# Attention scores of level 2 in column tiles, the levels and the quads over more slots, and k's blocks issued by ScalarE

## The edit

Level 2 joins the levels whose scores are computed in column tiles (`TILED`). The later levels move: level 4 from slot 6 to 7, level 5 from 7 to 8, level 6 from 8 to 9. The fade of q becomes a step of its own (`q_fade`), placed apart from the level. The quads' cross products go one chunk at a time over slots 8 and 9. `y`, `update` and `x` of each chunk come one slot later, so that the last `x` lies in the last slot, 17; the fade of the state keeps its slot. In slots 8 and 9 GpSimd does the low part of g after its attention steps and not before them. The blocks of k for the next half are issued by ScalarE in slots 11 to 14, 4 DMAs per slot, and no longer by SyncE (except for the first such load). The pieces of the w_in and w_out weights change their order, and w_out's last rows come in slots 10 to 15; v is loaded after the quads of q and k.

```diff
--- before.py
+++ after.py
@@ -100,17 +100,14 @@
 
     low_by = ["pool"] * 7 + ["dve", "dve", "pool"] * 2
     rows_left = wout_pieces[OUT_ALONE:]
-    by_dve = {4: win_pieces[6:7], 5: win_pieces[7:8], 6: win_pieces[8:9], 8: win_pieces[9:10],
-              9: win_pieces[10:11] + rows_left[7:8], 10: win_pieces[11:12] + rows_left[8:9]}
-    by_pool = {0: rows_left[0:1], 4: rows_left[1:2], 5: rows_left[2:3], 6: rows_left[3:4], 8: rows_left[4:5],
-               9: rows_left[5:6], 10: rows_left[6:7]}
+    by_dve = {4: win_pieces[6:8], 5: win_pieces[8:9], 9: win_pieces[9:12]}
+    by_pool = {0: rows_left[0:1], 2: rows_left[1:2], 3: rows_left[2:3]} | {10 + i: rows_left[3 + i:4 + i] for i in range(6)}
     first_of_slot = []
-    for slot in range(11):
+    for slot in range(FT + 3):
         first_of_slot.append(len(pieces))
         pieces += by_dve.get(slot, []) + by_pool.get(slot, [])
         low_by += ["dve"] * len(by_dve.get(slot, [])) + ["pool"] * len(by_pool.get(slot, []))
     W_PIECES = len(pieces)
-    first_of_slot += [W_PIECES] * (FT + 3 - len(first_of_slot))
     assert W_PIECES == len(win_pieces) + FT
     COLS_PER_PIECE = WP // P
 
@@ -180,6 +177,14 @@
     place[0] = kept_place
     STAGES = len(stages)
 
+    stage_of = [i % STAGES for i in range(W_PIECES - 3)] + [0, 1, 2]
+    LAST_IN_X = W_PIECES - 4
+
+    def staged(i):
+
+        return stage_of[:i + 1].count(stage_of[i])
+
+
 
 
     place[0] = base
@@ -337,7 +342,7 @@
 
 
     SQUARE = 5
-    TILED = (3, 4, 5)
+    TILED = (2, 3, 4, 5)
     IDENT_BUILT, BUILT = 2, 7 + 2 * LEVELS
     READER = { "k_rows": "act", "y": "dve", "update": "dve", "x": "dve"}
     level_by = {L: "act" if L >= SQUARE else "dve" for L in range(FIRST, LEVELS)}
@@ -356,30 +361,33 @@
     plan[0] = [("transpose", "q"), ("transpose", "k"), ("fade", 0)]
     plan[1] = [("level", 0)]
     plan[2] = [("level", 1)]
-    plan[3] = [("quad", "gate"), ("state", 0)]
-    for L in range(FIRST, LEVELS):
-        plan[4 + L - FIRST].append(("level", L))
-    plan[4] += [("quad", "diagonal")]
-    plan[5] += [("quad_sum", "diagonal"), ("quad_fade", 0)]
-    plan[6] += [("quad", "odd"), ("quad_sum", "odd")]
-    plan[7] += [("quad_fade", 1), ("quad", "cross")]
-    plan[8].insert(0, ("quad_sum", "cross"))
-    plan[9] += [("k_rows", 0)]
-    plan[10] += [("band", c) for c in range(CH)]
+    plan[3] = [("quad", "gate"), ("state", 0), ("q_fade", 2)]
+    plan[4] = [("level", 2), ("quad", "diagonal"), ("q_fade", 3)]
+    plan[5] = [("level", 3), ("quad_fade", 0), ("quad_sum", "diagonal")]
+    plan[6] = [("quad", "odd"), ("q_fade", 4), ("quad_sum", "odd"), ("quad_fade", 1)]
+    plan[7] = [("level", 4), ("q_fade", 5)]
+    plan[8] = [("cross", 0), ("level", 5), ("cross_sum", 0)]
+    plan[9] = [("q_fade", 6), ("cross", 1), ("cross", 2), ("level", 6), ("cross_sum", 1), ("cross_sum", 2)]
+    plan[10] = [("k_rows", 0)] + [("band", c) for c in range(CH)]
     for c in range(CH):
-        plan[11 + 2 * c] += [("y", c), ("update", c)]
-        plan[12 + 2 * c] += [("k_rows", c + 1)] * (c + 1 < CH) + [("x", c)]
-
-    plan[12] += [("next_sigmoid", 0)]
-    plan[13].insert(0, ("next_turn", 0))
+        plan[11 + 2 * c] += [("state_fade", c)]
+        plan[12 + 2 * c] += [("y", c), ("update", c)]
+        plan[13 + 2 * c] += [("k_rows", c + 1)] * (c + 1 < CH) + [("x", c)]
+
+    for r in range(PAIRS):
+        plan[11 + r] += [("next_k", r)]
+    plan[13] += [("next_sigmoid", 0)]
+    plan[14].insert(0, ("next_turn", 0))
     plan[14] += [("next_decays", 0)]
     plan[15] += [("next_decays", 1)]
-
-    LAST_LEVEL = 4 + LEVELS - 1 - FIRST
+    assert FIRST == 2 and LEVELS == 7
+
+    LOW_LAST = (8, 9)
 
     all_steps = [("transpose", "gate"), ("decays", 0)] + [s for slot in plan for s in slot]
 
     for s, follows in ((("next_sigmoid", 0), ("level", 3)), (("next_turn", 0), ("level", LEVELS - 1)),
+                       (("next_decays", 0), ("x", 1)), (("next_decays", 1), ("update", 2)),
                        (("diagonal_product", 1), ("level", FIRST))):
         if s in all_steps:
             all_steps.remove(s)
...
@@ -569,20 +577,21 @@
             load_quads("f", 0, 1, 1)
 
             def load_half(n, b, a, following):
-                load_v(b, a, n)
                 load_quads("q", b, a, n)
                 load_quads("k", b, a, n)
+                load_v(b, a, n)
                 if n == 1:
-                    for i in range(STAGES + ALONE_PIECES, W_PIECES - 1):
+                    for i in range(STAGES + ALONE_PIECES, LAST_IN_X + 1):
                         load_piece(i)
                 else:
                     store_x2(n - 2)
                 load_bands(n)
-                if n == 1:
-                    load_piece(W_PIECES - 1)
                 if following is not None:
-                    for t in blocks:
-                        load_blocks(t, *following, n + 1)
+                    load_blocks("f", *following, n + 1)
+                    if n == 1:
+                        for i in range(LAST_IN_X + 1, W_PIECES):
+                            load_piece(i)
+                    load_blocks("q", *following, n + 1)
                     load_quads("f", *following, n + 1)
 
             for n in range(1, HALVES):
...
@@ -775,18 +784,17 @@
                         pool.tensor_tensor(prod[ch][:, 0:CHUNK_COLS // 2].rearrange("p (j k d) -> p j k d", j=2, k=2),
                                            q_quad[:, ch, :, 1::2, :], k_quad[:, ch, :, 0::2, :], ALU.mult)\
                             .then_inc(quad_product, 1)
-                if s == "quad" and c == "cross":
+                if s == "cross" and not fine(n):
 
                     pool.wait_ge(quad_faded, (n - 1) * 3 + 3)
-                    for ch in range(CH):
-
-                        pool.wait_ge(small_ready, (n - 1) * 3 * CH + CH + ch + 1)
-                        for j in range(2):
-                            done = pool.tensor_tensor(
-                                prod[ch].rearrange("p (s j t d) -> p s j t d", s=2, j=2, t=2)[:, :, j, :, :],
-                                q_quad[:, ch, j, 2:4, :].unsqueeze(1).broadcast_to([P, 2, 2, D]),
-                                k_quad[:, ch, j, 0:2, :].unsqueeze(2).broadcast_to([P, 2, 2, D]), ALU.mult)
-                        done.then_inc(quad_product, 1)
+
+                    pool.wait_ge(small_ready, (n - 1) * 3 * CH + CH + c + 1)
+                    for j in range(2):
+                        done = pool.tensor_tensor(
+                            prod[c].rearrange("p (s j t d) -> p s j t d", s=2, j=2, t=2)[:, :, j, :, :],
+                            q_quad[:, c, j, 2:4, :].unsqueeze(1).broadcast_to([P, 2, 2, D]),
+                            k_quad[:, c, j, 0:2, :].unsqueeze(2).broadcast_to([P, 2, 2, D]), ALU.mult)
+                    done.then_inc(quad_product, 1)
                 if s == "y":
                     if fine(n):
                         if c == 0:
@@ -801,6 +809,7 @@
                         pool.tensor_tensor(v_diag[:, :].rearrange("p (r j d) -> p r j d", r=PAIRS, j=2), v_heads(c),
                                            own.unsqueeze(3).broadcast_to([P, PAIRS, 2, D]),
                                            ALU.mult).then_inc(v_diag_ready, 1)
+                if s == ("y" if fine(n) else "state_fade"):
                     if not leads_on(c, a):
                         return
                     if c == 0:
@@ -828,13 +837,12 @@
 
             def both(n, b, a, n1):
                 for slot in range(SLOTS):
-                    if slot == LAST_LEVEL:
-                        step("level", LEVELS - 1, n1, a, b)
-                    if 1 <= slot <= FT:
+                    if 1 <= slot <= FT and slot not in LOW_LAST:
                         gelu_low(n, slot - 1)
                     for s in plan[slot]:
-                        if s != ("level", LEVELS - 1):
-                            step(*s, n1, a, b)
+                        step(*s, n1, a, b)
+                    if slot in LOW_LAST:
+                        gelu_low(n, slot - 1)
                     for i in slot_pieces(n, slot):
                         weight_piece(i)
 
...
@@ -983,6 +991,16 @@
                             act.activation(q_T[:, :].rearrange("p (r i m) -> p r i m", r=PAIRS, i=CH)[:, :, i, :],
                                            ring[i][:, :].rearrange("p (r m) -> p r m", r=PAIRS),
                                            ACT.Copy).then_inc(q_ready, 1)
+                if s == "next_k" and not fine(n) and not final(n):
+                    r, m = c, n + 1
+
+                    act.wait_ge(small_ready, n * 3 * CH)
+                    for i in range(QUADRANTS):
+                        lo = SQ * (i % 2)
+                        width = min(SQ, D - lo)
+                        act.dma_start(k_blocks[i * SQ:(i + 1) * SQ, r, :, 0:width],
+                                      k_blocks_v[m // 2, m % 2, 2 * r + i // 2, :, :, lo:lo + width])\
```

(61 more changed lines are left out.)

## The computation

```python
# 1: gated linear attention; q, k, v, f_logit: (4, 8, 768, 48)
f = 1.0 / (1.0 + np.exp(-f_logit))
for t in range(S):
    state = f[:, :, t, :, None] * state + np.einsum('bhd,bhe->bhde', k[:, :, t], v[:, :, t])
    y[:, :, t] = np.einsum('bhd,bhde->bhe', q[:, :, t], state)
# 2: x: (3072, 384), w_in: (384, 2048), w_out: (2048, 384)
h = x @ w_in
g = h * (1.0 / (1.0 + np.exp(-1.702 * h)))
x2 = g @ w_out
# 3: four experts, w1: (4, 384, 1024), w2: (4, 1024, 384), p from domain_probs
for e in range(E):
    out += p[:, e:e + 1] * (np.maximum(x2 @ w1[e], 0.0) @ w2[e])
```

## The kernel as it stood

| | |
|---|---|
| time, median of 3 | 1399.07 us (1398.9 to 1399.49) |
| the profiled execution | 1400.24 us |
| its span on the core | 1398.2 us |
| granted TensorE clock, mean | 0.994 of full speed |
| busy: PE, weight loads | 1346.9 us (96%), 1252.6 us (90%) |
| busy: DVE, ACT, POOL | 907.7 (65%), 569.1 (41%), 633.7 us (45%) |
| slowest, fastest of the three | 1399.49, 1398.9 us |

### Its profile

How to read it: one execution, slowest core, us unless ns; L and a number is a source line. 1 busy time by engine, 2 the same in 40 slices (tenths; PEclk the granted TensorE clock), 3 DMA queues, 4 the chain that set the end, 5 groups by cost and what they waited for, 6 DMA issues and landing times.

```text
span 1398.2 us, 25455 instructions
## 1 busy us (share of the span) xinstructions
PE 1346.9 (96%) x10333; PEld 1252.6 (90%) x10333; DVE 907.7 (65%) x1356; ACT 569.1 (41%) x975; POOL 633.7 (45%) x719
## 2 busy tenths in 40 slices
PE   7789999999989898999999999999999999999999
PEld 6789898998989898998999999999999999999998
DVE  7786847576656766356666666666666666666666
ACT  5563534444444444345323333233332343333431
POOL 8777656565565647366311221221212553444430
PEclk9999999999999999999999999999999999999999
DMA  9534343343425250121101010101101102222111
GB/s 158 110 98 64 84 53 88 45 97 41 101 31 111 26 116 5 63 68 63 34 12 34 23 34 12 35 12 35 34 12 57 46 25 87 71 68 68 52 52 45
DMA packets 240197, 79.28 MB, mean 57 GB/s; under 512 B 189136, under 2 KB 238544, under 8 KB 240080
## 3 DMA queue, kind: packets, MB, share of 16 engines
q1 hardware_dynamic: 240080, 77.66, 24.4%
HBM read 67.83 MB, written 9.78 MB: 56 GB/s over the span
## 4 chain that ended last, share of the span: by engine, by line
PE 79%; POOL 13%; issue 4%; ACT 1%; DVE 1%; DMA 0%; SPq 0%; POOLq 0%; ACTq 0%; DVEq 0%
PE bank L1888 10%; PE bank L1886 10%; PE bank L1887 10%; PE bank L1822 9%; PE bank L1823 9%; PE bank L1821 9%; POOL k_T L759 4%; POOL g_l L823 4%; PE bank L1794 3%; PE bank L1551 3%; PE bank L1553 3%; PE bank L1552 3%; PE bank L1795 3%; PE bank L1796 3%; PE bank L1606 2%
## 5 line engine op out<-in xcount | busy, mean ns | idle before, releaser
L1500 DVE SCALAR_TENSOR_TENSOR acc<-bank,p_n,acc 128x384 f32<-128x384 f32 x384 | 235.7, 614 | 67.7 <-PE bank L1888 62.9
L823 POOL TENSOR_TENSOR g_l<-sig,g_h 128x384 fp32r<-128x384 f32 x128 | 162.5, 1270 | 209.5 <-ACT g_h L1066 209.5
L1888 PE MATMUL bank<-w_h,h_l 128*128 128x384 f32 x768 | 257.2, 335 | 0.0
L1886 PE MATMUL bank<-w_h,h_h 128*128 128x384 f32 x768 | 257.0, 335 | 0.0
L1887 PE MATMUL bank<-w_l,h_h 128*128 128x384 f32 x768 | 256.9, 334 | 0.0
L1484 DVE TENSOR_TENSOR bank<-bank,x_copy 128x512 f32<-128x512 f32 x192 | 124.6, 695 | 166.0 <-ACT x_copy L1163 102.4
L1823 PE MATMUL bank<-xs,we_l 128*128 128x512 f32 x528 | 206.4, 391 | 0.0
L1822 PE MATMUL bank<-xs,we_h 128*128 128x512 f32 x528 | 206.3, 391 | 0.0
L1821 PE MATMUL bank<-xs,we_h 128*128 128x512 f32 x528 | 205.4, 389 | 0.7 <-issue 0.7
L874 POOL TENSOR_TENSOR we_l<-we_raw,we_h 128x384 fp32r<-128x384 f32 x96 | 96.6, 1037 | 214.8 <-ACT we_h L1131 214.8
L1163 ACT ACTIVATE x_copy<-bank 128x512 f32<-128x512 f32 x144 | 86.1, 598 | 221.4 <-PE bank L1823 221.1
(11 more groups left out here) (153 smaller groups left out, 2438.6 us busy)
## 6 DMA issues: line engine op xcount, KB each, us to landing
we_raw<-in_moe_w SPq DMA_DIRECT2D x32, 384.0 KB, 4.0
w_raw<-in_moe_w SPq DMA_DIRECT2D x32, 384.0 KB, 3.3
v_sb<-in_v SPq DMA_DIRECT2D x48, 96.0 KB, 2.7
x_dram<-work SPq DMA_DIRECT2D x8, 576.0 KB, 3.2
x_raw<-x_dram SPq DMA_DIRECT2D x12, 384.0 KB, 4.5
f_raw<-in_f_logit SPq DMA_DIRECT2D x56, 72.0 KB, 2.1
q_raw<-in_q SPq DMA_DIRECT2D x56, 72.0 KB, 2.2
k_raw<-in_k SPq DMA_DIRECT2D x56, 72.0 KB, 2.0
```

Of the source, the lines that this page charges most:

```text
L823: pool.tensor_tensor(g_l[:, j % RING, :], sig[:, j % 2, :], g_h[:, j % RING, :].bitcast(F32), ALU.subtract).then_inc(gl_ready, 1)
L1500: dve.scalar_tensor_tensor(acc[:, pr * TT + i, :], y_bank[y % 3][:, 0:DM], p_n[:, col:col + 1], acc[:, pr * TT + i, :], ALU.mult, ALU.add) ...
L1886: pe.matmul(dst, hh, wh, start=f == 0, stop=False)
L1888: last = pe.matmul(dst, hl, wh, start=False, stop=f == 1)
```

## On the chip

The edit saved 1.0% of the run time.

The changed kernel takes 1385.19 us (median of 4 runs, 1383.04 to 1386.22) against 1399.28 us before: 14.1 us less, a ratio of 0.9896 with a 95% interval of 0.9879 to 0.9914. The forecast was 1376 us, so the direction is as forecast and the gain is 0.61 of its size (14.1 of 23.1 us).

The account below looks back on a forecast made before the run. TensorE, busy 68.05 of 72.30 us in a pass, was taken to set the time. Less work (12.6 us) and fewer waits (10.5 us) off 1399.1 us gave 1376 us, range 1366 to 1391 us.

Parts of the forecast that it names:

- the first term: Less work on TensorE: level 2 in column tiles saves 1.8 us in each of seven passes, 12.6 us in all.
- the second term: Fewer TensorE waits, for VectorE's reading of scores, k's fade and g_l: 1.5 us net per pass, 10.5 us in all.
- Level 2 in tiles costs 1.04 us in place of 2.84, 12.6 us in all: Level 2 in each pass: tiled, it should cost the same 1.04 us as level 3, saving 1.8 us per pass.
- no stage beside it could hold the gain back: Around level 2: no other stage limits the 12.6 us saving, since TensorE ran there without a pause.
- More slots remove most of TensorE's wait for VectorE's reading of scores, and of its wait for k_T: Ahead of level 5 and at GpSimd's fade of k: more slots and a moved q fade save at most 2.5 us per pass.
- The wait for g_l stays or grows: Slots 8 and 9: g_l, 6.1 us of waits in five passes, now comes behind the cross products, so no gain.
- k's DMA issues on ScalarE cost TensorE nothing: 16 DMA issues fall in slots where ScalarE is mostly idle, 0.91 us busy in 4.00, and should cost TensorE nothing.
- The last x in slot 17 can still hide: End of the pass: the last x still has two sets of output matmuls after y to hide behind.

## Review

### Why the prediction was right in its direction and too large in its gain

The main cause of the measured 14.1 us is that two gains don't add up. The tiles alone brought 11.4 us (1388.1 us), the new schedule alone 12.3 us (1387.2 us), and both together 14.1 us (1385.2 us), since in the new schedule the stretch up to level 5 of the attention scores is paced by a chain of waits through VectorE, ScalarE and GpSimd on which level 2's matmuls don't lie: with and without the tiles, level 5 starts 30.87 and 30.91 us into its pass of 18 slots. In the old schedule level 2's matmuls were a link of the chain, and with the tiles level 5 started 25.87 us into its pass in place of 27.93. The forecast was 1376 us, 23.1 us less than before, in two terms: 12.6 us for less work on TensorE and 10.5 us for fewer waits. In the six passes behind the first, TensorE's busy time fell by 5.2 us, where the first term makes 10.8, and its idle time by 5.9 us, where the second makes 9.0.

- "Level 2 in tiles costs 1.04 us in place of 2.84, 12.6 us in all": right as a price of the matmuls (5.2 us in five passes), and nearly right for the old schedule (11.4 us). Wrong was the step that no stage beside it could hold the gain back because TensorE ran without a pause around level 2. It ran so in the new schedule without the tiles, too, and there they were worth 2.0 us: with them it waits 0.56 us for g_l right behind level 2 and 0.37 us for GpSimd's fade of k (k_T) ahead of level 3. That an engine doesn't pause around an operation says nothing of the operation's slack; whether it is a link of the chain does, and that has to be read anew in each schedule.
- "More slots remove most of TensorE's wait for VectorE's reading of scores, and of its wait for k_T": half wrong. The wait for k_T fell from 3.4 to 1.9 us in five passes; the wait at level 5 for the reading of level 4 rose from 9.1 to 10.6 us, and level 5 itself from 7.8 to 10.8 us, half of this by the lower clock. The diff shows why: the plan puts the second fade of the quads, 3.06 us of VectorE, ahead of that reading, which the prediction did not look at. With this fade put behind the reading, and nothing else, the kernel took 1374.9 us, 10.3 us less.
- "The wait for g_l stays or grows": wrong in sign. It fell from 6.1 to 3.3 us in five passes. With the new schedule and no tiles the six passes have none worth a row (7.3 us before), and TensorE's idle time in them falls from 26.0 to 13.9 us although the wait at level 5 is longer, 13.1 us against 10.9. So what the schedule brings are the waits for g_l, for k_T and for q's split, and none at level 5. Which of its moves brings them, the levels, the separate fade of q, the quads' cross products, y one slot later or the order of the weights' pieces, was not separated.
- "k's DMA issues on ScalarE cost TensorE nothing": right as far as the runs can tell. With them on SyncE again the kernel took 1387.4 us, runs of 1384.5 to 1389.2 us against 1383.0 to 1386.2 us. The 4 us that the prediction took for ScalarE's idle slots, 277 to 281 us with 0.91 us busy, reach only into the last of the four slots concerned (11 to 14); over 261 to 281 us it was busy for 6.35 us of 20, so the reading comes to the same.
- "The last x in slot 17 can still hide": right; TensorE has no wait worth a row at the start of the later passes, and VectorE's wait of 2.24 us for the band (in slot 10 of the pass from 210.08 us) did not reach it.
- A cost not forecast: in two passes of the profiled execution the granted clock fell right behind level 5's wait, to a mean of 0.83 over 10 us in one of them, and they took 72.67 and 72.93 us where the pass of their kind at full clock took 71.46. That is 2.7 us in all, in a trace that was 14 us shorter. All passes but the first were at 1.00 before. The schedule without the tiles shows such a fall in two passes as well; with the quad fade moved, none of the six has one.

The likeness of the forecast 12.6 + 10.5 = 23.1 us to the 11.4 + 12.3 = 23.7 us of the parts alone is partly luck, as the second term was reached through the wrong wait; what was missing is that the terms share one stretch of time.

### What to carry to other kernels

Two changes that shorten the same stretch, one by less work on the busiest engine and one by fewer waits, have to be priced together: write down the chain of waits in the new order, and count work saved only where that engine lies on it. An engine that is busy for 96% of a kernel is not the pace of each stretch of it. Before spreading work over more slots, list for every in-order queue what stands ahead of the operation that frees the next matmuls' banks; here one entry of the plan, moved by one place, was worth 10.3 us, nearly three quarters of what the whole change brought.

### What the runs showed of the hardware

An elementwise product of two operands from SBUF on VectorE was held up by one on GpSimd in these rows, whatever its own size. VectorE's fade of k (128x24 elements) lasted 1.53 us beside GpSimd's fade of k_T from 235.96 to 237.49 us, and ended with it; that was in the kernel where this fade works on 4 of 48 columns. The full one of 128x288 elements took 1.77 us beside the same operation in the changed kernel, and 0.46 us where GpSimd was idle, with the fade moved behind level 4's reading. The Trainium skill, "SBUF — State Buffer", section "Who interferes with whom", states that a VectorE instruction with two SBUF inputs contends with a GpSimd instruction that reads SBUF, through a shared read interface; these rows agree. Here such an operation didn't become cheap by becoming small, but by standing where the other engine was idle.

The granted clock of TensorE fell right behind level 5's wait in some passes and not in others with a like wait. In the changed kernel TensorE stood idle for 2.12 us up to 311.70 us, and from 313 to 315 us the clock was 0.50 of full speed, the lower of its two levels of 2.4 and 1.2 GHz; level 5's matmuls took 2.53 us there and 1.84 us in the pass from 210.08 us, which had the same wait and stayed at 1.00. The two passes with such a fall lost 1.2 and 1.5 us by it, on top of the wait. With the quad fade moved and this wait down to 0.27 us, none of the six passes fell, and the mean clock of that execution was 0.998. In the kernel before, with waits of up to 1.9 us at this place, none of the six passes fell either. What decides between falling and not is open.
